# Dynamic convolution and MLP: the first tile's work moved from GpSimd to VectorE, its softmax, w_in loads and queues reordered

**Trace summary.** One profiled execution on the slowest core, in us unless ns is written; L12 is line 12 of the kernel. 1 busy time (PEld: TensorE's weight loads), 2 busy tenths in 40 slices (PEclk: granted clock), 3 DMA queues, 4 the chain that ended last, 5 costly groups with the idle time before them and its releaser, 6 DMA issues.

```text
span 1108.6 us, 21458 instructions
## 1 busy us (share of the span) xinstructions
PE 1082.1 (98%) x9150; PEld 744.7 (67%) x9150; DVE 804.2 (73%) x1118; ACT 660.3 (60%) x1353; POOL 492.7 (44%) x392
## 2 busy tenths in 40 slices
PE   7887999999999999999999999999999999999998
PEld 3454766767667667676676676776766766767666
DVE  6877786768787677877767878676878767687711
ACT  4653756656666556566566565665666655656654
POOL 0433544444545434444444454444454544444433
PEclk8888999999999999999999999999999999999999
DMA  8010200102011020200202020010201001000000
GB/s 248 4 62 14 76 18 18 61 18 76 15 54 40 8 72 18 74 18 17 76 4 76 16 76 18 18 61 18 76 15 58 36 11 68 17 16 18 18 18 15
DMA packets 14680, 45.41 MB, mean 41 GB/s; under 512 B 1788, under 2 KB 7932, under 8 KB 12408
## 3 DMA queue, kind: packets, MB, share of 16 engines
q1 hardware_dynamic: 14584, 44.03, 11.4%
HBM read 29.34 MB, written 12.58 MB: 38 GB/s over the span
## 4 chain that ended last, share of the span: by engine, by line
PE 92%; DVE 5%; ACT 1%; DMA 1%; SPq 0%; issue 0%; POOL 0%; ACTq 0%; POOLq 0%
PE out_ps L728 30%; PE out_ps L734 15%; PE h_ps L695 10%; PE h_ps L696 10%; PE h_ps L698 10%; PE h_ps L697 10%; PE h_ps L705 6%; PE t_ps L676 2%; DVE prod L467 2%; DVE conv L474 1%; DMA rawD<-in_moe_w_in_dram 1%; PE t_ps L679 1%; DVE gl L515 0%; SPq L254 0%; ACT gh L330 0%; ACT g L332 0%
## 5 line engine op out<-in xcount | busy, mean ns | idle before, releaser
L231 POOL TENSOR_TENSOR gl<-g,gh 128x512 f16<-128x512 f32 x384 | 490.7, 1306 | 607.3 <-ACT g L332 607.3
L330 ACT ACTIVATE gh<-h_ps 128x512 f16<-128x512 f32 x512 | 318.8, 623 | 233.7 <-PE h_ps L708 233.7
L728 PEld LDWEIGHTS out_ps<-wo,gh 128*128 128x128 f16 x4096 | 332.7, 98 | 40.7 <-issue 40.3
L728 PE MATMUL out_ps<-wo,gh 128*128 128x192 f16 x4096 | 359.8, 246 | 0.0
L332 ACT ACTIVATE g<-h_ps 128x512 f32<-128x512 f32 x512 | 323.3, 632 | 0.0
L515 DVE TENSOR_TENSOR gl<-g,gh 128x512 f16<-128x512 f32 x128 | 115.7, 904 | 230.5 <-ACT g L332 230.5
L474 DVE TENSOR_TENSOR conv<-conv,prod 128x768 f32<-128x768 f32 x186 | 223.4, 1201 | 1.1
L467 DVE TENSOR_TENSOR prod<-xbuf,taps 128x768 f32<-128x768 f32 x186 | 208.1, 1131 | 0.0
L695 PE MATMUL h_ps<-xT,whA 128*128 128x512 f16 x512 | 196.4, 384 | 7.9 <-ACT g L332 7.9
L734 PE MATMUL out_ps<-wo,gl 128*128 128x192 f16 x2048 | 190.6, 246 | 8.3 <-DVE gl L515 8.3
L696 PE MATMUL h_ps<-xT,wlA 128*128 128x512 f16 x512 | 196.0, 383 | 0.0
(11 more groups left out here) (70 smaller groups left out, 505.9 us busy)
## 6 DMA issues: line engine op xcount, KB each, us to landing
xbuf<-in_x_dram SPq DMA_DIRECT2D x15, 1344.0 KB, 5.6
out_dram<-stage SPq DMA_DIRECT2D x32, 384.0 KB, 2.3
taps<-in_weight_gen_dram SPq DMA_DIRECT2D x16, 224.0 KB, 5.9
xT_again<-xT SPq DMA_DIRECT2D x32, 64.0 KB, 1.9
rawO<-in_moe_w_out_dram SPq DMA_DIRECT2D x4, 384.0 KB, 10.5
rawA<-in_moe_w_in_dram SPq DMA_DIRECT2D x1, 1024.0 KB, 5.7
rawD<-in_moe_w_in_dram SPq DMA_DIRECT2D x2, 512.0 KB, 8.5
xbuf<-in_x_dram SPq DMA_DIRECT2D x2, 384.0 KB, 7.6
```

Of the source, the lines that this page charges most:

```text
L231: nc.gpsimd.tensor_tensor(gl[:, f % RING, :], g[:, f % RING, :], gh[:, f % RING, :], ALU.subtract).then_inc(s_gl_p, 1)
L330: nc.scalar.activation(gh[:, f % RING, :], h_ps[f % GROUP][:], ACT.Prelu, scale=SHRINK, alpha=SLOPE).then_inc(s_gh, 1)
L728: nc.tensor.matmul(out_of(j), gh[:, f % RING, j * P:(j + 1) * P], wo[:, f, part, :], start=f == 0 and j % 2 == 0 and part == 0, stop=False ...
```

**Old kernel.**

| What | Value |
|---|---|
| time, median of 3 | 1110.13 us (1110.12 to 1110.83) |
| profiled execution: time, span | 1110.37 us, 1108.6 us |
| TensorE matmuls busy | 1082.1 us (98%) |
| VectorE, ScalarE, GpSimd busy | 804.2, 660.3, 492.7 us |
| TensorE granted clock, mean | 0.988 |

**Computes.**

```python
def _attn_ref(x, weight_gen) -> np.ndarray:      # x (4, 4096, 192), weight_gen (4, 4096, 8, 7), float32
    B, S, D = x.shape
    H, K = (weight_gen.shape[2], weight_gen.shape[3])
    group = D // H
    w = weight_gen - np.max(weight_gen, axis=-1, keepdims=True)
    w = np.exp(w)
    w = w / (np.sum(w, axis=-1, keepdims=True) + 1e-09)
    pad = K - 1
    x_pad = np.concatenate([np.zeros((B, pad, D), dtype=np.float32), x], axis=1)
    idx = np.arange(S)[:, None] + np.arange(K)[None, :]
    x_unf = x_pad[:, idx, :].reshape(B, S, K, H, group)
    out = np.einsum('bshk,bskhg->bshg', w, x_unf)
    return out.reshape(B, S, D).astype(np.float32)

def _moe_ref(x, w_in, w_out) -> np.ndarray:      # x (16384, 192), w_in (192, 2048), w_out (2048, 192)
    h = x @ w_in
    g = np.maximum(0.01 * h, h)
    return (g @ w_out).astype(np.float32)
```

**Change tried.** In the first tile VectorE does all 16 subtractions for `gl`, and GpSimd starts with the second tile. The taps of the first two tiles get their softmax one step after the other in both halves before the first product. The copy of w_in's last 64 rows that goes to the first partitions is loaded first, then rows 0 to 127 in two halves of their columns, then the second copy; the magnitudes of w_in are taken from the first copy and the two halves. The sum of tile 0's convolution takes the last two products already added by VectorE. ScalarE splits the first w_in pieces before x, takes the first two leaky results before the first w_out piece, and does tile 1's x one step later. TensorE does `spread_top(1)` within hidden(0) and tile 1's transposes after project(2), and there are 14 instead of 8 warm-up matmuls in the second group. VectorE starts on tile 1's convolution right after tile 0's x.

```diff
-WARM_UP = (20, 8, 4)
+WARM_UP = (20, 14, 4)
...
-        HI_ORDER = [("A", 0), ("D", 0), ("A", 1), ("D", 1), ("O", 0), ("A", 2), ("D", 2), ("O", 1),
-                    ("A", 3), ("D", 3), ("O", 2), ("O", 3)]
-        HI_FIRST = 7
-        HI_IN = [3, 2, 0, 0]
-        LO_ORDER = [("A", 0), ("D", 0), ("A", 1), ("D", 1), ("O", 0), ("A", 2), ("D", 2), ("O", 1),
-                    ("A", 3), ("D", 3), ("O", 2), ("O", 3)]
+        PIECES = [("A", 0), ("D", 0), ("A", 1), ("D", 1), ("O", 0), ("A", 2), ("D", 2), ("O", 1),
+                  ("A", 3), ("D", 3), ("O", 2), ("O", 3)]
...
         def hi_done(piece):
-            return HI_ORDER.index(piece) + 1
-        def lo_on_vector(f):
-            return f % GROUP == GROUP - 1
+            return PIECES.index(piece) + 1
+        def lo_on_vector(q):
+            return q < NF or q % GROUP == GROUP - 1
...
-            for m in range(TILES):
-                for f in range(NF):
-                    if not lo_on_vector(f):
-                        lo_of_g(m * NF + f, f)
+            for q in range(NF, TILES * NF):
+                if not lo_on_vector(q):
+                    lo_of_g(q, q % NF)
...
                                  ).then_inc(s_x0, DMA)
-            sp.dma_start(rawA[:], w_in[0:P, :]).then_inc(s_rawA, DMA)
+            def load_last_rows(half):
+                sp.dma_start(rawD[half * DR:(half + 1) * DR, :], w_in[P:D, :]).then_inc(s_rawD[half], DMA)
+            load_last_rows(0)
             for half in range(2):
-                sp.dma_start(rawD[half * DR:(half + 1) * DR, :], w_in[P:D, :]).then_inc(s_rawD, DMA)
+                c = slice(half * FF // 2, (half + 1) * FF // 2)
+                sp.dma_start(rawA[:, c], w_in[0:P, c]).then_inc(s_rawA[half], DMA)
+            load_last_rows(1)
             for n in range(N_PIECES):
...
                              ).then_inc(s_rawO[n], DMA)
-            sp.dma_start(xbuf[:, 0, (HALO + SUB) * D:], x_rows[:, SUB * D:CHUNK * D]).then_inc(s_chunk[0], DMA)
+                if n == 1:
+                    sp.dma_start(xbuf[:, 0, (HALO + SUB) * D:], x_rows[:, SUB * D:CHUNK * D]).then_inc(s_chunk[0], DMA)
             load_chunk(1, 1)
...
                     copy_out(m - 1)
+                if i == (1 if m > 0 else 2) and not last:
+                    hi_of_x(m + 1)
+                if m == 0:
+                    for piece in PIECES[(5, 8, 11, 12)[i]:(8, 11, 12, 12)[i]]:
+                        split_hi(piece)
+                if i == (2 if m > 0 else 3) and not last:
+                    take_transposed(m + 1)
                 if i == (0 if m > 0 else 3) and m % 2 == 0 and m + 2 < TILES:
                     exp_taps(m // 2 + 1)
-                if i == 1 and 0 < m < TILES - 1:
-                    hi_of_x(m + 1)
-                if m == 0:
-                    for piece in HI_ORDER[HI_FIRST + sum(HI_IN[:i]):HI_FIRST + sum(HI_IN[:i + 1])]:
-                        split_hi(piece)
-                if i == 2 and not last:
-                    take_transposed(m + 1)
-                if n == 1:
-                    leaky(2, 0, 2)
-                    hi_of_x(1)
-                    leaky(2, 2, GROUP)
-                elif n + 1 < NG * TILES:
+                if n + 1 < NG * TILES:
                     leaky(n + 1)
...
             def exp_half(half):
-                act.wait_ge(s_softmax0, N_SOFTMAX * half + 2)
+                act.wait_ge(s_softmax0[half], 2)
                 nc.scalar.activation(half_taps(half), half_taps(half), ACT.Exp).then_inc(s_exp0, 1)
             exp_half(0)
-            act.wait_ge(s_rawA, DMA)
-            abs_w_in(w_abs[:, 0, :], rawA[:])
-            act.wait_ge(s_rawD, 2 * DMA)
-            abs_w_in(w_abs[0:DR, 1, 0:FF // 2], rawD[0:DR, 0:FF // 2])
-            abs_w_in(w_abs[DR:P, 1, 0:FF // 2], rawD[DR:P, FF // 2:FF])
             exp_half(1)
+            act.wait_ge(s_rawD[0], DMA)
+            for half in range(2):
+                c = slice(half * FF // 2, (half + 1) * FF // 2)
+                abs_w_in(w_abs[half * DR:(half + 1) * DR, 1, 0:FF // 2], rawD[0:DR, c])
+            for half in range(2):
+                c = slice(half * FF // 2, (half + 1) * FF // 2)
+                act.wait_ge(s_rawA[half], DMA)
+                abs_w_in(w_abs[:, 0, c], rawA[:, c])
+            split_hi(PIECES[0])
+            act.wait_ge(s_rawD[1], DMA)
+            split_hi(PIECES[1])
             hi_of_x(0)
-            for piece in HI_ORDER[:2]:
-                split_hi(piece)
             for n in range(2):
...
                 abs_wo(n)
-            for piece in HI_ORDER[2:HI_FIRST]:
+            for piece in PIECES[2:4]:
                 split_hi(piece)
-            leaky(0)
+            leaky(0, 0, 2)
+            split_hi(PIECES[4])
+            leaky(0, 2, GROUP)
             for n in range(NG * TILES):
...
                 elif n > 0:
-                    dve.wait_ge(s_softmax0, N_SOFTMAX * half + n)
-                r = slice(0, SUB * H)
+                    dve.wait_ge(s_softmax0[half], n)
+                r = slice(half * SUB * H, (half + 1) * SUB * H)
                 softmax_op(half_taps(half).rearrange("p (r k) -> p r k", k=K), tap_stat[:, 0, r], tap_stat[:, 1, r], n
-                           ).then_inc(s_softmax0, 1)
+                           ).then_inc(s_softmax0[half], 1)
...
             def step(n):
                 m, i = n // NG, n % NG
...
                         convolve(m + 2, sum(CONV_AHEAD_IN[b] for b in range(2, i)) + k)
-                else:
+                elif n > NG:
                     lo_of_g(n * GROUP + GROUP - 1, n % NG * GROUP + GROUP - 1)
...
-                dve.wait_ge(s_w_abs, 1)
+                dve.wait_ge(s_w_abs, 4)
                 nc.vector.tensor_tensor(w_abs[:, 0, 0:1024], w_abs[:, 0, 0:1024], w_abs[:, 0, 1024:2048], ALU.max
                                         ).then_inc(s_w_top, 1)
-                dve.wait_ge(s_w_abs, 3)
                 dve.wait_ge(s_w_top, 1)
...
             def lo_pieces(first, last):
-                for piece in LO_ORDER[first:last]:
+                for piece in PIECES[first:last]:
                     split_lo(piece)
+            def conv1(first, last):
+                for n in range(first, last):
+                    convolve(1, n)
+            def group0(i):
+                for f in range(i * GROUP, (i + 1) * GROUP):
+                    lo_of_g(f, f)
             def first_tile():
-                for n in range(5):
-                    convolve(1, n)
+                dve.wait_ge(s_softmax0[1], N_SOFTMAX)
+                dve.wait_ge(s_chunk[0], DMA)
+                conv1(0, 1)
+                take_transposed(0)
+                conv1(1, 4)
+                w_out_top()
+                lo_pieces(2, 4)
+                w_scales(1)
+                dve.wait_ge(s_w_scale, 6)
+                nc.vector.tensor_scalar(w_back[:], w_unscale[:, 0:1], w_unscale[:, 1:2], 1.0 / SHRINK, ALU.mult,
+                                        ALU.mult).then_inc(s_w_back, 1)
+                dve.wait_ge(s_w_back, 3)
+                nc.vector.tensor_scalar(out_scale[:, 0, :], x_unscale[:], w_back[:], None, ALU.mult
+                                        ).then_inc(s_scales0, 1)
+                conv1(4, 6)
+                lo_pieces(4, 5)
+                group0(0)
                 lo_pieces(5, 7)
-                lo_of_g(GROUP - 1, GROUP - 1)
-                for n in range(5, 8):
-                    convolve(1, n)
+                conv1(6, 9)
                 lo_pieces(7, 8)
-                for n in range(8, 11):
-                    convolve(1, n)
+                conv1(9, 11)
+                group0(1)
                 lo_pieces(8, 10)
-                lo_of_g(2 * GROUP - 1, 2 * GROUP - 1)
-                for n in range(11, N_CONV):
-                    convolve(1, n)
+                conv1(11, N_CONV)
                 lo_pieces(10, 11)
+                group0(2)
                 lo_of_x(1)
-                lo_of_g(3 * GROUP - 1, 3 * GROUP - 1)
                 lo_pieces(11, 12)
...
                 dve.wait_ge(s_chunk[1], DMA * 2)
-                for n in range(N_SOFTMAX):
+                for n in range(2):
+                    softmax(1, n)
+                group0(3)
+                for n in range(2, N_SOFTMAX):
                     softmax(1, n)
                 dve.wait_ge(s_softmax, N_SOFTMAX)
-                for n in range(3):
+                for n in range(4):
                     convolve(2, n)
-                lo_of_g(4 * GROUP - 1, 4 * GROUP - 1)
-                for n in range(3, CONV_AHEAD):
+                lo_of_g(NF + GROUP - 1, GROUP - 1)
+                for n in range(4, CONV_AHEAD):
                     convolve(2, n)
...
             dve.wait_ge(s_taps0, DMA)
-            for n in range(N_SOFTMAX):
-                softmax0(0, n)
-            dve.wait_ge(s_softmax0, N_SOFTMAX)
+            for ops in (range(0, 2), range(2, N_SOFTMAX)):
+                for half in range(2):
```

(54 more changed lines are left out.)

**Predicted.** TensorE bounds the kernel; 16.2 us idle and some 7 us of lowered clock allow about 24 us at most. Following the queues gave 18 us ahead, less a little for the clock: 1093.5 us, range 1088 to 1100.

**Outcome.** The edit saved 1.6% of the run time.

| | before | after |
|---|---|---|
| time, median of 4 | 1110.48 us (1110.12 to 1112.68) | 1093.16 us (1092.04 to 1094.64) |
| ratio, with 95% interval | | 0.9841 (0.9823 to 0.9858) |
| span of the profiled execution | 1108.6 us | 1090.3 us |

A second measurement of the same kernel, beside other runs, gave 1092.37 us and a ratio of 0.985 (0.9833 to 0.9868). The gain is 17 us. The profiled execution is the fastest of the four, at 1092.04 us; all executions of both kernels are fast ones, and still those of the new kernel differ by up to 3 us.

What follows compares the result with a forecast made beforehand.

Steps and rivals of the forecast that it cites:

- following the queues: All engines by measured durations: hidden(2) at 41 us (46.8 before), project(4) at 72 (84.9), tile 2's convolution near 85 (96).
- the early start: Kernel start: w_scale 2 us sooner, tile 1's convolution from 24 instead of 35 us; time won counts one for one.
- the rival: VectorE: its 1.9 us are its own, the twelve subtractions come on top, about 1116 us; chance of slower 0.02.
- alone a draw: VectorE, first tile: 7 us of added subtractions against about 1 us off some seven convolution instructions and a w_in piece.
- hidden(0): TensorE's start: with w_scale 2 us sooner, hidden(0) begins 1 us sooner.
- a clock that falls once in between: TensorE: a little, of no stated size, taken off the 18 us gain for one fall of the clock.
- the left-over wait: TensorE at 94.65 us: the 6 us wait shrinks to 2 or 3 us and the slow clock after it goes.

**Why the prediction was right, and where its steps were not.**

**The main cause.** 1093.5 us was predicted and 1093.16 measured; executions of the new kernel differ by up to 3 us, so that the two agree to 0.3 us is luck. The kernel gained 17 us because TensorE, which bounds every later tile, lost its waits of the first 100 us and stayed at full clock behind them: idle time between 28 and 95 us fell from 16.2 to 5.4 us (10.8 us), and the stretches with a granted clock of 0.79, 0.74 and 0.87 (16 us from 28, 11 us from 63 and 17 us from 95) now have 1.00. By busy time that clock had cost 0.21 x 11.8 + 0.26 x 11.0 + 0.13 x 17.0 = 7.6 us, an estimate, and 10.8 + 7.6 = 18.4 us is the difference of the profiled spans (18.3). Three parts of the change made it together: the earlier scale of w_in, with VectorE's idle time used for tile 1's convolution; ScalarE's first leaky results ahead of the w_out piece; and GpSimd silent while VectorE works through the chain that everything waits for. Each of these parts undone in the new kernel cost time: the old loads 3.4 us by the medians, ScalarE's old queue 3.5, the late convolution 1.9, the subtractions back on GpSimd 2.1. By the ratios to the old kernel on the same chip it is 4 to 5, 4.5 to 5.5, 3 to 4 and 1.6 to 2.6 us, the last not clear of the noise, though its profile shows 2.3 us. The parts overlap: the last one alone, put into the old kernel, gave 5.5 us. The added warm-up matmuls have no effect clear of the noise (1093.78 us with 8, 1092.37 with 14 and 1093.29 with 26 on the same chip). A fourth part was not undone by itself, though the traces show it at work: ScalarE takes all four leaky results of group 2 before it waits for tile 1's scale. The old one waited 7.64 us with two of them behind it, which made TensorE wait 3.72 us within hidden(3), and with the subtractions moved alone, in the old order, TensorE still waited 3.11 us there. What the fourth part gives by itself, and what the new order of the softmax and the last two products added beforehand give, is not shown.

**Right: following the queues.** The prediction walked every queue by the old trace's durations. It had hidden(2) at 41 us (41.64 came), hidden(3) at 49.5 (49.70), hidden(4) at 59.5 (59.47), project(4) at 72 (71.63), tile 2's convolution and its scale done near 85 (84.19). The walk gave 18 us ahead at tile 2, and its transposes start 18.4 us sooner.

**Right: the early start counts in full.** With w_in loaded and measured in the old way the kernel took 1096.58 us: VectorE waited 3.70 us for the magnitudes, hidden(0) started 2.7 us later, and nothing behind it made that up. With tile 1's convolution begun late it took 1095.08 us.

**Right: the rival was named and was wrong.** The rival was that VectorE's 1.9 us per convolution instruction are its own, for 1116 us. They are GpSimd's doing. With GpSimd's twelve subtractions put back on scratch tiles that nobody reads, the kernel went from 1093 to 1102.25 us.

**Wrong step: "alone a draw" for the moved subtractions.** The prediction set all twelve, 7 us, against seven slowed convolution instructions and a slowed w_in piece of tile 1. With that move alone the old kernel took 1104.66 instead of 1110.2 us. Only six of the twelve stand ahead of tile 1's scale, where VectorE sets the pace: 3.6 us, against 7.7 us freed (eight instructions at 0.9 to 0.97 us). The price of a subtraction was right, but the cost was summed over the tile, where it had to be summed up to the point that others wait for. In the total this didn't show: the time came from the walk through the queues, where the subtractions stood in their places, and in the new kernel the move is worth only 2 to 3 us.

**Mis-sized: hidden(0).** It was to begin 1 us sooner and began 0.36 us sooner (26.96 against 27.32). Its input was ready at 26.08 us; TensorE still had four warm-up matmuls at half clock, 1.91 us of them. In an execution in which they ran at full clock (1.03 us), it began at 25.92 us.

**The clock.** The prediction took off a little for a clock that falls once in between. In the profiled execution, the fastest, it didn't fall between 28 and 95 us. The other three had a lower mean clock (0.997, 0.995 and 0.996 against 0.998) and took 1092.95, 1094.64 and 1093.37 us, so for the median a small deduction was fair.

**Mis-sized before the runs: ScalarE's queue.** ScalarE's old queue in the new kernel (the w_out piece ahead of the first leaky results, with `spread_top(1)` behind hidden(0)) was expected to cost 1.3 us, since VectorE's later chain would hide it, and cost 3.5 by the medians. It isn't hidden, since VectorE's subtractions wait for the same leaky results. In the profile 2.1 us are the wait and the half clock behind it; a late load and a later fall of the clock make up the rest of the 4.2 us between the spans, so the queue's own cost may be nearer to 2 than to 3.5 us.

**Right in size, wrong in place: the left-over wait.** The 6 us wait of project(4) for its last subtraction was to shrink to 2 or 3 us. It is gone. What is left comes one step later, 1.59 us in project(5) for the subtraction of group 5 and 1.12 us behind it for a leaky result, 2.7 us in all, so that the size came out is in part luck. Hurrying that subtraction alone left a ratio of 0.9836 against 0.9841: GpSimd started sooner too, the subtraction took 1.64 us, and TensorE still waited 1.54 us for it. Giving VectorE groups 4 to 6, those of the second tile, as well removed the wait: 1089.72 against 1092.37 us.

**What to carry to other kernels.**

GpSimd's work isn't free while VectorE is the engine that others wait for: weigh what each of its instructions adds to a busy VectorE (0.9 to 0.97 us here) against the 0.6 us that VectorE would need to do it itself, and count both only up to the result that is waited for. A kernel bound by TensorE still gains one for one in its first tile; there, walk each engine's queue by measured durations and look for an instruction that waits ahead of one that could run. When a wait is shortened, ask which engine starts sooner for it, and what that slows.

**What the hardware showed that was not expected.**

What GpSimd adds is no factor of two but about 0.9 us for a VectorE instruction that meets it, whatever its size: in the kernel after, 128x768 convolution instructions go from 0.95 to 1.91 us, in the old one a 128x512 subtraction from 0.68 to 1.65, and in the new one even a 128x4 scalar operation from 0.17 to 1.08. VectorE's timeline in a later tile, and GpSimd's beside it:

```profile
142.17 0.88 DVE L444 TENSOR_SCALAR x_top<-x_top 128x4 int32<-128x4 int32 x1
143.08 1.08 DVE L448 TENSOR_SCALAR x_unscale<-x_top 128x4 int32<-128x4 int32 x1
144.19 1.09 DVE L453 TENSOR_SCALAR x_scale<-x_unscale 128x4 int32<-128x4 int32 x1
```

```profile
141.86 3.40 POOL L228 TENSOR_TENSOR gl<-g,gh 128x512 f16<-128x512 f32 x3 [3.00 <-ACT g L334]
```

A third of 3.40 us is 1.13 us, so GpSimd's three instructions should end near 142.99, 144.13 and 145.26 us (an estimate, the line gives only their sum). VectorE's three end at 143.05, 144.16 and 145.28 us. So each seems to be held until the GpSimd instruction of that moment is done, and the engines take turns. The counts fit: between 36 and 95 us of the old kernel fifteen of GpSimd's subtractions meet a busy VectorE, and fifteen of VectorE's instructions are slowed (0.9 to 0.97 us each), one for each; three more, from 70.64 us, fall where VectorE is idle and cost it nothing. So the price goes by the number of GpSimd's instructions, not by that of VectorE's.

A reduction with one input doesn't meet it: at 110.55 us of the kernel after one runs within GpSimd's 3.84 us from 108.97 us and takes 0.94 us. This is its summary by line in the kernel after, with durations in ns as least, median and greatest of 31:

```profile
L481 DVE TENSOR_REDUCE x_top<-conv x31: 937/943/953, 49.8 to 1029.4; 128x4 f32<-128x768 f32 x31
```

The hold goes both ways: three subtractions on GpSimd take 3.40 us at 126.77 us of the kernel after, where VectorE is mostly idle, and 5.32 us in the first tile of the old kernel.

The lowered clock isn't a fixed function of the wait before it. In the old kernel a wait of 4.20 us at 36.17 us was followed by matmuls at half clock (0.59 us); with only the subtractions moved, a wait of 4.19 us at the same place was followed by 0.38 us. The 2.96 us of idle time ahead of tile 0's transposes were followed by 1.03 us for eight of them in the profile of the new kernel and by 0.62 us in that of the last variant (groups 4 to 6 on VectorE too). And the 1.13 us wait near 87 us, close behind one of 1.59 us, was followed by 0.39 us in one execution of the new kernel and by 0.61 us in the one with 26 warm-ups. What decides it, the runs don't show.
